# The maxima of the first scores: exchange between a head's two quadrants by one TensorE product

**Profiler page.** How to read it: one execution, slowest core, us unless ns; L and a number is a source line. 1 busy time by engine, 2 the same in 40 slices (tenths; PEclk the granted TensorE clock), 3 DMA queues, 4 the chain that set the end, 5 groups by cost and what they waited for, 6 DMA issues and landing times.

```text
span 1171.3 us, 22789 instructions
## 1 busy us (share of the span) xinstructions
PE 1121.8 (96%) x8480; PEld 999.3 (85%) x8480; DVE 1023.0 (87%) x1682; ACT 878.4 (75%) x1370; POOL 414.2 (35%) x284
## 2 busy tenths in 40 slices
PE   5878889999999999999999999999999999999998
PEld 3444458999999999999999999997788888888887
DVE  6998989999999999999999999988867676776762
ACT  4577798888888888888888888856766666575673
POOL 2443324343342333433423334335524334342200
PEclk9898999999999999999999999999999999999999
DMA  9998973211212122102121121121463545545441
GB/s 328 396 383 318 328 251 133 75 50 47 85 39 72 43 65 78 48 29 85 50 75 34 62 85 40 41 89 41 131 199 117 191 131 164 158 144 170 127 161 46
DMA packets 94544, 149.69 MB, mean 128 GB/s; under 512 B 10992, under 2 KB 58096, under 8 KB 94448
## 3 DMA queue, kind: packets, MB, share of 16 engines
q1 hardware_dynamic: 94448, 148.41, 38.0%
HBM read 91.23 MB, written 57.15 MB: 127 GB/s over the span
## 4 chain that ended last, share of the span: by engine, by line
PE 83%; DVE 10%; issue 4%; ACT 2%; DMA 1%; POOL 0%; SPq 0%; DVEq 0%; ACTq 0%; POOLq 0%
PE ps_y L73 11%; PE ps_y L75 11%; PE ps_y L74 11%; PE ps_h L73 6%; PE ps_h L75 6%; PE ps_h L74 6%; PE ps_o L73 5%; PE ps_o L75 5%; PE ps_o L74 5%; PE ps_h L1481 4%; PE ps_h L1483 4%; PE ps_h L1482 4%; DVE kT L639 1%; PE ps_s L461 1%; DVE small L645 1%
## 5 line engine op out<-in xcount | busy, mean ns | idle before, releaser
L1072 POOL TENSOR_TENSOR den<-den,h_abs 128x576 f32<-128x576 f32 x128 | 223.0, 1742 | 389.9 <-ACT den L1025 389.9
L73 PE MATMUL ps_y<-g_hi,wout_hi 128*128 128x288 f32 x1024 | 303.2, 296 | 1.6 <-ACT wp_out L572 1.6
L74 PE MATMUL ps_y<-g_lo,wout_hi 128*128 128x288 f32 x1024 | 302.1, 295 | 0.0
L75 PE MATMUL ps_y<-g_hi,wout_lo 128*128 128x288 f32 x1024 | 301.1, 294 | 0.0
L73 PEld LDWEIGHTS ps_y<-g_hi,wout_hi 128*128 128x128 f32 x1024 | 191.8, 187 | 1.9 <-ACT wp_out L572 1.9
L75 PEld LDWEIGHTS ps_y<-g_hi,wout_lo 128*128 128x128 f32 x1024 | 192.9, 188 | 0.0
L74 PEld LDWEIGHTS ps_y<-g_lo,wout_hi 128*128 128x128 f32 x1024 | 192.1, 188 | 0.0
L73 PE MATMUL ps_h<-x_hi,wp_hi 128*128 128x288 f32 x512 | 152.2, 297 | 1.2 <-DVE wp_lo L1087 1.1
L74 PE MATMUL ps_h<-x_lo,wp_hi 128*128 128x288 f32 x512 | 151.0, 295 | 0.0
L75 PE MATMUL ps_h<-x_hi,wp_lo 128*128 128x288 f32 x512 | 150.5, 294 | 0.0
L1019 ACT ACTIVATE h_abs<-ps_h 128x576 f32<-128x576 f32 x128 | 83.3, 651 | 83.4 <-PE ps_h L75 83.3
(11 more groups left out here) (174 smaller groups left out, 2478.0 us busy)
## 6 DMA issues: line engine op xcount, KB each, us to landing
wp_scratch<-wp_out SPq DMA_DIRECT2D x32, 512.0 KB, 6.0
wp_lo<-wp_scratch SPq DMA_DIRECT2D x32, 512.0 KB, 4.2
c_scratch<-terms SPq DMA_DIRECT2D x32, 512.0 KB, 2.8
c_raw<-c_scratch SPq DMA_DIRECT2D x32, 512.0 KB, 4.5
k_main<-in_k SPq DMA_DIRECT2D x16, 576.0 KB, 7.2
q_main<-in_q SPq DMA_DIRECT2D x16, 576.0 KB, 6.9
v_main<-in_v SPq DMA_DIRECT2D x16, 576.0 KB, 7.5
y_scratch<-y_out SPq DMA_DIRECT2D x16, 576.0 KB, 3.4
```

The costliest lines, as they stand in the source:

```text
L73: pe.matmul(out, lh, rh, start=first, stop=False)
L74: pe.matmul(out, lh, rl, start=False, stop=False)
L75: return pe.matmul(out, ll, rh, start=False, stop=last)
L1072: pool.tensor_tensor(den[s % 3][:, :, :], den[s % 3][:, :, :], h_abs[:, :, :], ALU.mult)\
```

**Timings so far.**

- median of three runs: 1172.51 us
- profiled execution, span: 1171.3 us
- PE busy: 1121.8 us (96%)
- DVE busy: 1023.0 us (87%)
- ACT busy: 878.4 us (75%)
- POOL busy: 414.2 us (35%)
- DMA: 149.69 MB, mean 128 GB/s
- L645, the row maximum, starts: sixteen times, 9.6 us to 146.9 us

**Reference program.**

```python
def sm_attn(qq, kk, vv):
    s = scale * np.matmul(qq, kk.transpose(0, 1, 3, 2))
    s = s - np.max(s, axis=-1, keepdims=True)
    a = np.exp(s)
    a = a / (np.sum(a, axis=-1, keepdims=True) + 1e-09)
    return np.matmul(a, vv)
p_packed = sm_attn(p, k, v)                # p: 8 x 8 x 32 x 64; q, k, v: 8 x 8 x 576 x 64
out = sm_attn(q, p_packed, p_packed)
...
x = moe(out)                               # 4608 tokens, 512 -> 2048 -> 512, rational function between
return moe2(x)                             # 4608 tokens, 512 -> 1024 -> 512, softmax-linear unit and norm between
```

**Patch.** The four copies on VectorE go. In their place TensorE multiplies `max1` by `swapped`, a 128x128 matrix that exchanges the quadrants of a head and holds -ATT_SCALE, into two columns of PSUM (`ps_other1`); VectorE's last step reads these. VectorE normalises the packed product of the group before between the row maximum and that last step. The matrix is built once from the identity with two more VectorE instructions, and takes 512 bytes a partition of a gap in SBUF. TensorE's product stands between the turn of the last queries and the turn of the packed values.

```diff
--- before.py
+++ after.py
@@ -133,7 +133,8 @@
     NS = RUN
     k_main = [sb(f"k_main{i}", [P, RUN, DB, PACK]) for i in range(2)]
     q_main = [sb(f"q_main{i}", [P, RUN, DH]) for i in range(2)]
-    offset += 4 * WI
+    swapped = sb("swapped", [P, GH // 2, 2, PACK])
+    offset += 4 * (WI - P)
     p_in = [sb(f"p_in{i}", [P, DH]) for i in range(2)]
     v_main = [sb(f"v_main{i}", [P, 2, PAIRS, DH]) for i in range(2)]
     kT = sb("kT", [P, RUN, DB, PACK])
@@ -156,7 +157,7 @@
     w_raw = [sbuf.at(f"w_raw1_{n}", [P, WI], sbuf.w_in + 32768 + 4 * WI * n) for n in range(PARTS)]
     w_raw += [sbuf.at(f"w_raw1_{PARTS + n}", [P, WO, DM], sbuf.w_out + 32768 + 4 * WI * n) for n in range(PARTS)]
 
-    max1, other1, nmax1 = (small[:, 2 * n:2 * n + 2] for n in range(3))
+    max1, nmax1 = (small[:, 4 * n:4 * n + 2] for n in range(2))
     sum1 = [small[:, 6 + 2 * i:8 + 2 * i] for i in range(2)]
     sum1g, rsum1 = (small[:, 10 + n:11 + n] for n in range(2))
     max2, sum2, sum2g, rsum2 = (small[:, 12 + n * NS:12 + (n + 1) * NS] for n in range(4))
@@ -171,6 +172,7 @@
     turn_q = ps_turn[:, 2:4, :]
     scores2 = ps_s2[:, :, 0:HALF]
     ps_sum1 = ps_s2[:, 0, HALF:HALF + 1]
+    ps_other1 = ps_s2[:, 0, HALF + 2:HALF + 4]
     ps_pack = ps_s2[:, 1, HALF:HALF + DH]
     turn_pack = ps_s2[:, 1, HALF + DH:HALF + DH + P]
     by_half = lambda a: a.rearrange("p (a n) -> p a n", a=2)
@@ -232,7 +234,7 @@
     s2_done = sem("s2_done")
     wp_done = sem("wp_done")
     max1_ready = sem("max1_ready")
-    other1_ready = sem("other1_ready")
+    other1_done = sem("other1_done")
     nmax1_ready = sem("nmax1_ready")
     exp1_ready = sem("exp1_ready")
     sum1_done = sem("sum1_done")
@@ -439,6 +441,14 @@
             wait_for(pe, wp_act_out, 2 * jobs_before(i) - 1)
             pe.transpose(turn_q8, q_pair(i, PAIRS - 1), ident[:, :]).then_inc(qT8_done, 1)
 
+        def other_maxima(pe, i):
+            if i == 0:
+                pe.wait_ge(same_row_ready, 3)
+            pe.wait_ge(max1_ready, i + 1)
+            wait_for(pe, nmax1_ready, i)
+            pe.matmul(ps_other1, swapped.rearrange("p r u n -> p (r u n)"), max1, start=True, stop=True,
+                      skip_group_check=True).then_inc(other1_done, 1)
+
         def turn_queries(pe, i):
             wait_for(pe, qT_out, i)
             wait_for(pe, wp_act_out, 2 * jobs_before(i))
@@ -484,6 +494,7 @@
             if i >= 1:
                 pack(pe, i - 1)
             turn_last_queries(pe, i)
+            other_maxima(pe, i)
             if i >= 1:
                 turn_packed(pe, i - 1)
             job_block(pe, i, 0)
@@ -497,6 +508,7 @@
         b, c, d, e, f = range(JOBS - LAST_JOBS, JOBS)
         pack(pe, last - 1)
         turn_last_queries(pe, last)
+        other_maxima(pe, last)
         turn_queries(pe, last)
         job_block(pe, last, 0)
         turn_packed(pe, last - 1)
@@ -631,6 +643,8 @@
         dve.wait_ge(consts, 2)
         rows = ident.rearrange("p (r u n) -> p r u n", r=2, n=PACK)
         dve.tensor_tensor(same_row[:, :, :], rows[:, :, 0, :], rows[:, :, 1, :], ALU.add).then_inc(same_row_ready, 1)
+        for u in range(2):
+            dve.tensor_scalar(swapped[:, :, u, :], rows[:, :, 1 - u, :], -ATT_SCALE, None, ALU.mult).then_inc(same_row_ready, 1)
 
         def turn_keys(dve, i):
 
@@ -643,13 +657,11 @@
         def row_max(dve, i):
             dve.wait_ge(s1_done, i + 1)
             dve.tensor_reduce(max1, scores1, AX.X, ALU.max).then_inc(max1_ready, 1)
-            dve.wait_ge(max1_ready, i + 1)
-            for n in range(GH):
-                other = dve.tensor_scalar(other1[head(n ^ 1), :], max1[head(n), :], -ATT_SCALE, None, ALU.mult)
-            other.then_inc(other1_ready, 1)
-            dve.wait_ge(other1_ready, i + 1)
+
+        def common_max(dve, i):
+            dve.wait_ge(other1_done, i + 1)
             wait_for(dve, exp1_ready, i)
-            dve.scalar_tensor_tensor(nmax1, max1, -ATT_SCALE, other1, ALU.mult, ALU.min).then_inc(nmax1_ready, 1)
+            dve.scalar_tensor_tensor(nmax1, max1, -ATT_SCALE, ps_other1, ALU.mult, ALU.min).then_inc(nmax1_ready, 1)
 
         def turn_probs1(dve, i):
             dve.wait_ge(exp1_ready, i + 1)
@@ -714,6 +726,7 @@
             row_max(dve, i)
             if i >= 1:
                 normalized_pack(dve, i - 1)
+            common_max(dve, i)
             if i >= 2:
                 second_sums(dve, i - 2)
             turn_keys(dve, i + 1)
@@ -728,8 +741,9 @@
         last = GROUPS - 1
         inverse_sum1(dve, last - 1)
         row_max(dve, last)
+        normalized_pack(dve, last - 1)
+        common_max(dve, last)
         early["x_lo"](dve, 0)
-        normalized_pack(dve, last - 1)
         early["block_lo"](dve, 0)
         second_sums(dve, last - 2)
         packT_low(dve, last - 1)
```

**Forecast.** The prediction took VectorE to set the pace of the attention turns. Fifteen turns at 0.65 us give 9.8 us, less 1.8 us for the DMA: 1172.5 - 8 = 1164.5 us, range 1160.5 to 1170.

**Outcome.** The edit saved 0.54% of the run time.

Over 20 runs each the kernel before takes 1173.32 us (median) and the changed one 1166.55 us. The ratio is 0.9946 with a 95% interval of 0.9925 to 0.9967, so about 6.3 us are gained (3.9 to 8.8); the two medians lie 6.8 us apart. The profiled execution went from 1171.3 to 1163.6 us.

What follows compares the result with a forecast made beforehand.

Steps and rivals of the forecast that it cites:

- VectorE's time in a steady attention turn: First 150 us, sixteen attention turns: VectorE sets the pace, busy for 8.6 us of a steady turn of 8.97 us.
- The sum of a turn: Steady attention turn: 0.72 us of VectorE removed, 0 to 0.1 us of waiting left, 0.65 us gained; fifteen turns 9.8 us.
- the product's length: TensorE's added product: a comparable 128-column turn takes 0.33 us, so done about 0.4 us after the row maximum.
- That the normalisation hides most of TensorE's round trip: After the row maximum: VectorE normalises for 0.35 us while TensorE multiplies, leaving a wait of 0 to 0.1 us.
- What the prediction expected of the other engines: Attention turns: negated maximum reaches ScalarE about 0.3 us sooner, TensorE's packed turn may start some 0.8 us sooner.
- The deduction of 1.8 us for the DMA: Attention turns: about 3.15 MB per steady turn needs 380 GB/s against 398 at best; 1.8 us taken off the gain.
- a stretch of 11.00 us: A later stretch of the attention turns, read as already running longer than VectorE's work asks.
- That all behind the attention only starts earlier: Everything after about 150 us was expected to start earlier and change in no other way.
- The way to a slower kernel: Saturated DMA turns saved time into waits for keys, values or instructions; shifted stores delay the next stage: 1175 us; slower: 0.06.

**Why the prediction was right, with one term too large.**

**The main cause is VectorE's time in a steady attention turn, and it was forecast.** The change takes the turn from 8.97 to 8.39 us, and VectorE's busy time in it from 8.62 to 7.92 us. That it is the product in the copies' place, and not the new order of VectorE's instructions, is shown by running each alone. With the copies kept and only the normalisation of the packed product moved ahead of them, the kernel took 1.0008 times the time of before (0.9999 to 1.0017). With TensorE's product in the copies' place and the normalisation left behind the last step of the maxima, it took 0.9967 (0.9953 to 0.9982), 3.9 us less. Both together took 0.9946 (0.9925 to 0.9967), 6.3 us less. The steady turns of the four kernels are 8.97, 8.92, 8.69 and 8.39 us.

**The sum of a turn: forecast 0.65 us, measured 0.58.** The prediction took away 0.72 us, which is 0.68 us of copies and 0.04 us of handover, and expected that VectorE would wait 0 to 0.1 us for TensorE. The copies took 0.75 us with both of their handovers, and the wait is 0.22 us: from the end of the row maximum to the start of the last step it is 0.48 us, not 0.4. In the new order VectorE's instructions overlap a little more, which gives back 0.05 us; the new order alone took as much off the turn. So 0.75 - 0.22 + 0.05 = 0.58 us. Over fifteen turns that is 8.7 us, where the prediction had 9.8 us. The term that was too large is thus the gain of a turn, because the wait was sized too small. The prediction took the product's length from a 128-column transpose (0.33 us); the trace draws the two-column product's two instructions as 0.38 us. Few columns did not make it short.

**That the normalisation hides most of TensorE's round trip: it hides about half.** When the last step stood directly behind the row maximum, VectorE waited 0.47 us a turn; with the normalisation between them it waits 0.22 us. The order of two independent instructions is worth 0.3 us a turn here, half of the turn's gain, and 0.05 us without the product. In the time of the whole kernel the two cannot be told apart so well: 3.9 us less with the product alone (2.1 to 5.5) against 6.3 us with both (3.9 to 8.8). What the prediction expected of the other engines came true: the negated maximum, which ScalarE needs, is ready 1.38 us after the row maximum starts, where it was 1.65 us, and TensorE's turn of the packed values starts 1.06 us after it, where it was 2.01 us (forecast: 0.3 and 0.8 us sooner).

**The deduction of 1.8 us for the DMA: near in size, its cause not shown.** Fifteen turns of 0.58 us are 8.7 us, and 6.3 us were measured, 2.4 us short (the interval of the ratio allows anything from nothing to 4.8 us). The prediction reasoned from two readings. It added up 3.15 MB of transfers for a turn, 380 GB/s at the new pace; the changed kernel moved 393 GB/s in a turn of 8.39 us, about 3.3 MB, so it was nearer to the limit than forecast. And it took a stretch of 11.00 us for a slow one. That stretch is not a turn: it runs from one row maximum past the next, which starts at 107.23 us, and VectorE is busy for 10.27 us of it. The turns there took 9.17 and 12.73 us.

The two profiled executions do not show the shortfall in the turns. From the third row maximum to the last, thirteen turns took 122.6 us before and 114.5 us after, 8.1 us less, where 13 x 0.58 is 7.5 us. What the turns took beyond the steady length sums to 6.0 us before and to 5.5 us after. So it was partly luck that the deduction came near.

Two further kernels ask the question directly. Cutting the loads of q, k and v from the third turn on, so that the DMA share fell from 1.0 to about 0.5 (light loads, in what follows), left the kernel before nearly where it was (0.9992, 0.9976 to 1.0008). The changed kernel with the same cut, in four executions, went to 0.9913 (0.9893 to 0.9932) of the kernel before. Between these two kernels lie 9.3 to 9.6 us, the full 8.7 us and a little more. The intervals of the difference still overlap, so that the DMA takes a part is possible and not proved. Where it could cost something is visible in the changed kernel's timeline of TensorE, in the middle of 72 products that wait for nothing:

```profile
84.47 1.09 PE L429 MATMUL ps_s<-v_main,probs1T 64*32 64x64 f32 x63
87.33 0.33 PE L429 MATMUL ps_s<-v_main,probs1T 64*32 64x64 f32 x9 [1.76 <-issue]
```

The semaphores of all 72 were satisfied at the first; "issue" says that the profile shows no releaser. Such stalls stood in the kernel before too (1.14 and 2.63 us) and in neither kernel with light loads. That these are waits for instructions behind the data's packets is the likeliest reading, and no run here looks at it directly. The Trainium skill, "DMA: Bandwidth & Descriptors", section "Queues, rings and completion order", says that one queue row is kept for the runtime's own transfers, refills among them, and that each DMA engine takes turns between its rows packet by packet. This case's page lists queues of the kind "instruction" (q14 with 36 packets before), and the stalls vanish with the data's load.

**A second effect that the prediction did not have: TensorE's granted clock.** It is plainest in the kernel before with light loads, which has no such stalls. TensorE waits 0.9 to 1.9 us in front of the turn of the packed values, and 2.95 us once. After some of these waits it ran at 1.2 instead of 2.4 GHz for a while, and three times that cost much, behind waits of 2.95, 1.40 and 1.39 us. In the first two of these turns eight transposes took 1.97 us, where they take 1.09 us at the full clock. The second scores came late, VectorE waited 1.54, 0.56 and 0.66 us for them, and the turns took 10.70, 9.71 and 9.82 us instead of 8.97. The length of the wait does not decide it. Other waits of 1.4 us were followed by the full clock, and so was the same wait of 2.95 us in the kernel before with all loads, whose turn took 8.97 us. Nor does a lower clock always cost time: with all loads one turn of 8.97 us had a mean granted clock of 0.67, because VectorE did not have to wait in it.

The times of whole executions go with the clock. Of ten executions of the kernel before with light loads, the five with a mean granted clock of 0.990 or more took 1169.06 to 1170.03 us and the five below took 1171.76 to 1175.95. The median of the first five lies 8.3 us above the changed kernel with light loads, close to 8.7 us. Of the twenty executions of the changed kernel with all loads, the six at 0.993 or less had a median of 1169.7 us and the other fourteen of 1165.7. The clock is thus a rival to the DMA for the missing 2.4 us, and no run here separates the two: a stall leaves TensorE idle as well. With all loads, VectorE's waits for the second scores sum to 4.3 us in the first 200 us before and to 0.9 us after. Of the 4.3 us, 0.8 fall in the second turn, 1.7 behind the stall of 2.63 us, and 1.8 behind the last turn. With light loads the mean granted clock between 20 and 130 us is 0.90 in the kernel before and 0.98 in the changed one, in which TensorE's waits are shorter. This is read from traces and was not isolated by a run. The Trainium skill, "TensorE: Matmul & The Clock Gate", section "What's actually happening", says that the low clock is the resting state and that activity releases it. The trace agrees as far as it goes: the lower clock follows some of TensorE's idle stretches, and not others of the same length.

**That all behind the attention only starts earlier: right.** The last row maximum starts 8.2 us earlier (146.9 to 138.7), the first `ps_y` product 7.6 us (180.2 to 172.6), and the span ends 7.7 us earlier. The first two turns gave nothing in this execution: the third row maximum starts at 24.2 us in both. In the kernel with the product alone it started at 22.9 us and in the changed kernel with light loads at 22.8 us, so the changed kernel's 24.2 us looks like a delay of the one execution.

**The way to a slower kernel did not come about.** The prediction's way to 1175 us was that the saturated DMA turns the saved time into waits for loads. Landing times rose (between 40 and 130 us, for values from 6.1 to 7.0 us, for keys from 7.3 to 8.8 us), but the loads are issued early enough: VectorE waited for no load after the first keys.

**What to carry to other kernels.**

When VectorE sets the pace and TensorE has gaps, a tiny move across partitions can be worth giving to TensorE as a product with an exchange matrix. What counts is the round trip against the instructions removed (here 0.48 us against 0.75 us), not the columns. Put an independent VectorE instruction between the question and the answer: here that doubled the gain of a turn (0.28 to 0.58 us). Work out the gain from the steady turn, cut windows at the turns' own starts, and then look for what becomes scarce at the new pace. Here the DMA's share was at 1.0 already and TensorE's clock varied; which of them kept back part of the gain stays open.

**What the runs showed of the hardware.**

The four copies on 32 partitions cost nearly as much as one instruction of 576 elements. The kernel before, groups of VectorE from 40 to 290 us (busy us, mean ns of one, idle before):

```profile
L645 DVE TENSOR_REDUCE small<-ps_s 128x2 f32<-128x576 f32 x12 | 8.9, 739 | 0.0
L648 DVE TENSOR_SCALAR small<-small 32x2 f32<-32x2 f32 x48 | 7.7, 160 | 0.9
```

Each handles two numbers per partition and takes 160 ns; four in a row take 0.68 us, so they don't overlap, while the normalisation starts 0.08 us before the instruction ahead of it ends. The Trainium skill, "VectorE: DVE Perf Modes", section "Two Vector instructions with no wait between them", gives a rule that fits: an instruction whose input or output starts in another quadrant of partitions than the last one's is held until all earlier ones are done. Each copy changes quadrants on both sides.

The turn in which GpSimd forms two weight differences costs VectorE 1.7 us before and 1.8 us after. Timelines of VectorE and then of GpSimd, first in the kernel before, then in the one with the product alone:

```profile
59.18 2.45 DVE L688 TENSOR_TENSOR probs<-probs,small 128x576 f32<-128x576 f32 x1
```

```profile
56.33 4.69 POOL L780 TENSOR_TENSOR win_lo<-w_raw,win_hi 128x1024 fp32r<-128x1024 f32 x2 [0.83 <-ACT win_hi L529]
```

```profile
57.58 1.60 DVE L700 TENSOR_TENSOR probs<-probs,small 128x576 f32<-128x576 f32 x1
```

```profile
53.88 4.69 POOL L794 TENSOR_TENSOR win_lo<-w_raw,win_hi 128x1024 fp32r<-128x1024 f32 x2 [0.59 <-ACT win_hi L541]
```

The same subtraction takes 0.76 us in other turns. Before, it starts at 59.18 and ends at 61.63, 0.61 us after GpSimd's pair ends at 61.02. With the product alone it starts later against the pair, takes only 1.60 us, and again ends 0.61 us after it (59.18 against 58.57); in the changed kernel it takes 2.53 us and ends 0.60 us after. So the end of GpSimd's work, and not the start of the subtraction, sets when it ends. The Trainium skill, "SBUF — State Buffer", section "SBUF: two separate sides", calls the port pair that the two engines share an exclusive lock, held for a whole instruction; by it a VectorE instruction with two inputs in SBUF can be held up by a GpSimd instruction that reads SBUF. The trace agrees in kind, and no run here removes GpSimd's work to show it.
